# Gathering TensorE's waits at the head of each attention visit, in a fused recurrent attention and two-MLP kernel

### What does this kernel compute?

```python
def _attn_ref(q, k, v, alpha):
    B, H, S, D = q.shape                      # 4, 8, 768, 48
    state = np.zeros((B, H, D, D))
    for t in range(S):
        state = alpha[:, :, t, :, None] * state + np.einsum('bhd,bhe->bhde', k[:, :, t], v[:, :, t])
        y[:, :, t] = np.einsum('bhd,bhde->bhe', q[:, :, t], state)
    return y

def _moe_ref(x, w_in, w_out):                 # x 3072 x 384, w_in 384 x 2048, w_out 2048 x 384
    h = x @ w_in
    g = h * np.clip(h + 3.0, 0.0, 6.0) / 6.0
    return g @ w_out

def _moe2_ref(x, w_in, w_out):
    r = np.maximum(x @ w_in, 0.0)
    return (r * r) @ w_out
```

### Which lines change?

The waits of a visit now stand in one function at its head: the decayed state, the masked scores of the tile, its values, and the reloaded keys. `attend` and `add_up` have no waits left. The waits for the tile's queries and for the parted halves of the tile before are gone from the head, and `score_later`, for every tile but the first one that it scores, keeps only the waits for that tile's queries and for `attended`; the waits for scaled keys and for the masked tile before are gone from it. The matmuls and their order are the same.

```diff
--- before.py
+++ after.py
@@ -904,12 +904,12 @@
                                 last.then_inc(scored, 1)
 
             def score_later(t):
-                pe.wait_ge(k_scaled, t + 1)
-                pe.wait_ge(q_scaled, t + 1)
-                pe.wait_ge(masked, pieces_of(t - 1))
+
                 if with_output(t):
+                    pe.wait_ge(q_scaled, t + 1)
                     pe.wait_ge(attended, t - BATCH)
                 else:
+                    pe.wait_ge(q_scaled, t + 1)
                     pe.wait_ge(y_made, t)
                     pe.wait_ge(x_hi, hi_parts(t - 1))
                     pe.wait_ge(x_lo, hi_parts(t - 1))
@@ -942,14 +942,14 @@
                                                     start=not crossed and j == 0, stop=True, skip_group_check=True)
                 return last
 
-            def carry_straight(t):
+            def wait_for_visit(t):
+
 
                 pe.wait_ge(state_decayed, t - BATCH + 1)
                 pe.wait_ge(masked, pieces_of(t))
-                pe.wait_ge(q_scaled, t + 1)
-                pe.wait_ge(x_hi, hi_parts(t - 1))
-                pe.wait_ge(x_lo, hi_parts(t - 1))
-                carry_on(t, 0)
+                wait_values(pe, t)
+                if BATCH < t <= LAST_SUMMED + 1:
+                    pe.wait_ge(keys_loaded, 16 * (t - BATCH))
 
             def carry_crossed(t):
                 pe.wait_ge(attended, t - BATCH + 1)
@@ -981,8 +981,6 @@
                 last.then_inc(y_made, 1)
 
             def attend(t):
-                wait_values(pe, t)
-                pe.wait_ge(masked, pieces_of(t))
                 for j in range(PAIRS):
                     for parity in range(2):
                         head = 2 * j + parity
@@ -1007,8 +1005,6 @@
                 last.then_inc(u_made, 1)
 
             def add_up(t):
-                pe.wait_ge(keys_loaded, 16 * (t - BATCH + 1))
-                wait_values(pe, t)
                 for j in range(PAIRS):
                     for parity in range(2):
                         head = 2 * j + parity
@@ -1112,7 +1108,8 @@
                 if g >= LAG:
                     project(g - LAG)
                 for t in tiles_at(g, attend_at):
-                    carry_straight(t)
+                    wait_for_visit(t)
+                    carry_on(t, 0)
                     attend(t)
                     if BATCH < t <= LAST_SUMMED + 1:
                         add_up(t - 1)
```

### What does the profiler show before the change?

How to read it: one execution, slowest core, us unless ns; L and a number is a source line. 1 busy time by engine, 2 the same in 40 slices (tenths; PEclk the granted TensorE clock), 3 DMA queues, 4 the chain that set the end, 5 groups by cost and what they waited for, 6 DMA issues and landing times.

```text
span 860.5 us, 15379 instructions
## 1 busy us (share of the span) xinstructions
PE 851.6 (99%) x6312; PEld 705.4 (82%) x6312; DVE 329.4 (38%) x466; ACT 328.0 (38%) x586; POOL 315.2 (37%) x248
## 2 busy tenths in 40 slices
PE   8999999999999999999999999999999999999998
PEld 7788888888888888888888888888888888888886
DVE  8877545565445556422334312211211211211111
ACT  4663443333343333333444423333333323332332
POOL 2844443433443434432333332333323323322332
PEclk9999999999999999999999999999999999999999
DMA  9743223233223233200323000000000100100101
GB/s 351 294 108 92 43 76 105 74 90 77 70 71 102 79 89 78 63 15 6 109 75 111 1 0 23 15 1 9 28 1 0 37 1 1 37 0 1 37 1 38
DMA packets 67496, 51.84 MB, mean 60 GB/s; under 512 B 50785, under 2 KB 57185, under 8 KB 67425
## 3 DMA queue, kind: packets, MB, share of 16 engines
q1 hardware_dynamic: 67424, 50.84, 19.4%
HBM read 40.60 MB, written 8.26 MB: 57 GB/s over the span
## 4 chain that ended last, share of the span: by engine, by line
PE 96%; DMA 1%; POOL 1%; ACT 1%; DVE 0%; SPq 0%; issue 0%; ACTq 0%; DVEq 0%
PE h_ps L1050 45%; PE o_ps L1063 45%; PE att_all L923 1%; PE att_all L939 1%; DMA w_in_raw<-w_in 1%; PE att_all L992 1%; PE att_all L1018 1%; POOL g_parts L522 1%; POOL inputs L517 0%; DVE inputs L699 0%; POOL inputs L512 0%; SPq L400 0%; PE h_ps L976 0%; ACT k_tok L561 0%; PE att_all L901 0%
## 5 line engine op out<-in xcount | busy, mean ns | idle before, releaser
L522 POOL TENSOR_TENSOR g_parts<-h_act,g_parts 128x512 fp32r<-128x512 f32 x192 | 255.4, 1330 | 523.3 <-ACT g_parts L603 523.3
L1063 PE MATMUL o_ps<-g_parts,w_out_hi 128*128 128x512 f32 x1152 | 327.1, 389 | 1.6 <-POOL g_parts L522 1.6
L1050 PE MATMUL h_ps<-x_parts,w_in_hi 128*128 128x512 f32 x1152 | 295.3, 392 | 0.0
L1063 PEld LDWEIGHTS o_ps<-g_parts,w_out_hi 128*128 128x128 f32 x1152 | 216.1, 188 | 47.0 <-POOL g_parts L522 2.0
L1050 PEld LDWEIGHTS h_ps<-x_parts,w_in_hi 128*128 128x128 f32 x1152 | 214.4, 188 | 45.4
L603 ACT ACTIVATE g_parts<-h_act 128x512 fp32r<-128x512 f32 x192 | 121.4, 632 | 272.3 <-PE o_ps L1063 244.1
L787 DVE SCALAR_TENSOR_TENSOR h_act<-h_ps,h_gate 128x512 f32<-128x512 f32 x96 | 66.4, 691 | 290.5 <-ACT h_gate L598 290.5
L1063 PE MATMUL o_ps<-g_parts,w_out_lo 128*128 128x512 f32 x576 | 165.6, 389 | 0.0
L1050 PE MATMUL h_ps<-x_parts,w_in_lo 128*128 128x512 f32 x576 | 161.9, 389 | 0.0
L1050 PEld LDWEIGHTS h_ps<-x_parts,w_in_lo 128*128 128x128 f32 x576 | 108.1, 188 | 22.7
L1063 PEld LDWEIGHTS o_ps<-g_parts,w_out_lo 128*128 128x128 f32 x576 | 108.1, 188 | 22.5
(11 more groups left out here) (114 smaller groups left out, 375.3 us busy)
## 6 DMA issues: line engine op xcount, KB each, us to landing
inputs<-att_in SPq DMA_DIRECT2D x18, 772.0 KB, 4.5
w_in_raw<-w_in SPq DMA_DIRECT2D x8, 768.0 KB, 7.9
w_out_raw<-w_out SPq DMA_DIRECT2D x8, 768.0 KB, 8.9
result<-inputs SPq DMA_DIRECT2D x18, 256.0 KB, 2.3
inputs<-v_in SPq DMA_DIRECT2D x20, 192.0 KB, 2.8
k_tok<-turned_keys SPq DMA_DIRECT2D x18, 192.0 KB, 2.9
x_mid<-att_in SPq DMA_DIRECT2D x4, 772.0 KB, 8.4
turned_keys<-x_mid SPq DMA_DIRECT2D x36, 64.0 KB, 2.3
```

The lines of the kernel that those rows point to most:

```text
L522: nc.gpsimd.tensor_tensor(g_parts[:, g % 2, 1, :], h_act[:, g % 2, :], g_parts[:, g % 2, 0, :].bitcast(F32), ALU.subtract).then_inc(g_lo, 1)
L1050: last = nc.tensor.matmul(h_ps[g % 2][:, :], w[:, m, cols], x_parts[:, n % 2, part, m, :], start=m == 0 and i == 0, stop=m == KT - 1 and i ...
L1063: return nc.tensor.matmul(o_ps[m][:, :], w[:, f, m * P:(m + 1) * P], g_parts[:, g % 2, part, :], start=f == 0 and w is w_out_hi and part = ...
```

### How long did it take before?

| | |
|---|---|
| time, median of 3 | 862.19 us |
| time of the profiled execution | 862.18 us |
| its span | 860.5 us |
| TensorE matmul busy | 851.6 us, 99% |
| TensorE weight load busy | 705.4 us, 82% |
| VectorE, ScalarE, GpSimd busy | 38%, 38%, 37% |
| TensorE's share of the chain that ended last | 96% |
| granted clock | 1.0 |
| weight loads idle ahead of the carry's first (L939), "issue" | 7.0 us in 20 gaps |
| time from issue to landing of the `k_tok` loads, min / median / max | 2.8 / 2.9 / 3.8 us |

### What happened to the run time?

The kernel needs nearly the same time, 0.2% less.

The kernel after the change takes 860.78 us, the median of 14 runs (859.13 to 862.09); the kernel before took 862.33 us in its 14 runs (860.49 to 864.31). The ratio is 0.998, with a 95% interval of 0.9973 to 0.9988. The medians differ by 1.55 us, the interval stands for 1.0 to 2.3 us: faster, and within 0.5% as forecast.

A forecast was written before the change was run, and what follows sets the result against it. TensorE, busy 99% of the span, was taken to bound the kernel. Head and seams gave some 0.07 us a visit, 1.4 us over twenty; with part lost, 1.1 us off 862.19 made 861.1 us, range 858.9 to 862.9.

The forecast's parts named there:

- The bound: Over the whole kernel: even 0.15 us gained a visit would bring only 3.0 us, under 0.5%.
- The class: Whole kernel time: a change within 0.5%, given a chance of 0.92.
- The head: Start of a visit: five waits cost at most 0.09 us beyond usual spacing, four remain; gain given as 0.02 us.
- The three seams: Between the groups inside a visit: each hides about 0.02 us of waits, together 0.05 us a visit.
- supposed pace: Small matmuls inside a visit: true pace taken as 0.43 us for 32, against 0.45 to 0.48 us seen.
- The waits probably already run ahead of the matmuls: TensorE's queue in the visits: part of the 1.4 us gain will be lost, leaving 1.1 us.
- The keys' wait moved ahead: Ahead of the carry: 0.71 us stalls in eighteen visits would give about 875 us; slower by over 0.5% given 0.03.

### Why was the prediction right, and where its sum was not?

The main cause of the measured outcome, 862.33 to 860.78 us, is that the scores have two waits left ahead of them instead of four. (A visit is a run of small matmuls between large products of 512 columns, in five groups: carry, attend, sums, scores, crossed carry; the first and the last of the twenty have no sum group.) With only these two left out of the kernel before it took 860.92 us, against 862.52 us for the kernel before in the same group; with only these two put back into the changed kernel it took 862.46 us. Each time the start of the scores moved by 0.08 us in each of the 18 visits that have a sum group, 1.4 us in all.

The forecast was 861.1 us, within 0.5%, and its frame held: TensorE is busy 99% of the span, so waits that no other engine holds up can bring only what they cost to issue. That the total came so near was partly luck: of the terms that were summed to it, none had the size that was measured. Point by point:

- The bound. "Even 0.15 us a visit would bring only 3.0 us": the visit fell by 0.08 us, from 2.33 to 2.25. The class, within 0.5%, rests on this bound and was no luck.
- The head was given 0.02 us of a gap of 0.09 us over the usual spacing of 0.23 us. It gave nothing, and the gap isn't made of waits at all: it is 0.32 us from the last large product to the visit's first matmul with two waits, with five, and with sixteen added to the change's own.
- The three seams between the groups of a visit were given about 0.02 us each, from a supposed pace of 0.43 us for 32 matmuls. This is the step that failed, though the sum came out: two seams gave nothing, and the scores' gave 0.08 us. With the sum group's two waits alone moved away, and with the attend group's two alone, the visit stayed at 2.33 us. No group has the supposed pace: the attend group takes 0.45 us with its waits or without, and the sum group, whose 0.45 us was read as its pace, needs 0.36 us when one wait is left behind it. Dividing a group's time by its matmuls and calling the rest the seam's price shared out a cost that sat in one place.
- "The waits probably already run ahead of the matmuls": right for all places but one. Added waits were free up to sixteen at the head, four ahead of the attend group and four ahead of the sum group; ahead of the scores the second added one already cost 0.10 us.
- The keys' wait moved ahead by 0.71 us, with a price of 875 us if each visit stalled for it. No stall is seen at the head, which stayed at 0.32 us; that load is issued eleven microseconds earlier. The fear was sound in kind: in a run that moved the wait for the next tile's queries to the head, these came late from GpSimd, the heads grew from 0.32 to about 0.85 us in 15 visits, and the kernel took 870.82 us, 7 us of it from these visits.

Why the scores' place and not the others: the sequencer, the part of TensorE that issues its instructions, comes to it with the least in hand. The traces show this directly, since a wait that isn't carried by a matmul or weight load is a record of its own. Here are the two ahead of the scores in the kernel before, of the first visit and then of the visit at 107 us (time of one in ns, first and last start in us):

```profile
L909 PEldq EVENT_SEMAPHORE  x1: 51/51/51, 45.5 to 45.5; - x1
L911 PEldq EVENT_SEMAPHORE  x1: 51/51/51, 46.0 to 46.0; - x1
L909 PEldq EVENT_SEMAPHORE  x1: 51/51/51, 107.9 to 107.9; - x1
L911 PEldq EVENT_SEMAPHORE  x1: 51/51/51, 108.0 to 108.0; - x1
```

L911, the one that stands for the end of the attend group, starts 0.71 us after that group in the first visit. The instruction with that wait does so in the changed kernel in every visit, and with the sum group put first in every visit that has one: 0.71 us is when that wait is met, and the scores follow 0.11 us later, at 0.82. In the first visit L909 starts 0.22 us after the attend group, long before, and costs nothing; that is why two waits fewer bring nothing there. With a sum group in between the sequencer comes to L909 only 0.68 us after the attend group, and to L911 0.11 us later, at 0.79, which is 0.08 us later than need be: the whole gain of the change. With sixteen waits added at the head, on the other hand, their instructions were through more than 3 us ahead of the visit's first matmul, and 32 among large products, which start every 0.23 us, left no gap. Why the sequencer falls behind within a visit, 80 small matmuls at about 14 ns apiece, is argued from these starts, not measured by itself.

The counts on the pages say how waits are packed: two to an instruction of their own, with an odd one carried by the matmul or weight load behind them. The change left out 138 waits and 60 instructions, the two waits ahead of the scores alone 40 and 20, and every other kernel in this study has the count that this rule gives. It also gives the price: one wait added ahead of the scores is free (three waits, one instruction of their own) and two are not (four waits, two instructions).

The Trainium skill bears on this in its page "Perfetto Trace Analysis", section "Sequencer Loop", which has the sequencer push each engine instruction into a queue and go on; the starts above agree with it. The same page, section "Sequencer-only Instruction (DRAIN, etc)", says that the time such an instruction waits for its semaphore is not in the profile. The trace agrees: in the first visit L911 starts 0.50 us behind L909, where 0.11 us is the usual distance, and its record is 51 ns long like any other. The Trainium skill's page "Advanced Engine Details and Errata", section "Network/Comms", gives 50 to 100 ns for reading a semaphore from the sequencer; here a met wait costs 0.05 to 0.06 us once nothing hides it.

Two things stay open. The 0.09 us at the head is not waits, but what it is was not measured. The page "TensorEngine Tiling (Array Packing)", section "Key Properties", of the Trainium skill says that a change of tiling mode drains TensorE; the head is where 128-row products give way to tiles of 48 rows, and no run here separates that. And the scores' remaining wait, for the end of the attend group, was not tried away.

### What carries over to other kernels?

Price a met wait (one whose semaphore already has its value) by where it stands, not by its number: here it was free behind large products and cost some 0.05 us, or 0.11 us for an instruction of two, once a run of small matmuls had used up the sequencer's lead. So the waits to thin out are those late in such a run, and a wait less helps there if it takes away an instruction and no other wait sets the start. They needn't vanish: moving one a group earlier does it, as the kernel with the queries' wait ahead of the sum group shows (2.20 us a visit, 860.07 us), but only as far as the data is surely there, since with the same wait put at the head 15 visits took 0.48 us more each. And before gaps are shared out over several waits, look for the wait instructions in the view of their source lines, and put a dose of extra ones at each place, different from visit to visit, so that one trace gives the curve.

### What did the runs show of the hardware?

- A met wait on TensorE's sequencer costs 0.05 to 0.06 us when exposed (8 to 16 added waits, four places), and nothing seen when 32 of them stand among products of 512 columns.
- Waits that no matmul carries are instructions of their own that hold two each; one takes 51 ns and the next starts 0.106 us after it. 138 waits fewer made 60 instructions fewer.
- A wait of TensorE for its own earlier group isn't free even in order: with the scores right behind the attend group they start 0.82 us after it, where the next group starts 0.45 us after it if it doesn't wait, and 0.73 us if that is the only wait.
- The start of the kernel moved the profiled spans more than the change did: the first scores started between 38.76 and 43.93 us, with 1.4 to 1.6 us of it one wait for GpSimd that was there in 13 profiles and missing in one.
